# Attention, mixture of experts and a maximum network: taking the inverse of a unit's softmax sums one unit later on VectorE

## The edit

The inverse of a unit's sums is no longer issued behind the last turn of that unit. It is issued one unit later, between the two additions of the first scores that the following unit makes ahead for the unit after it. The last two units are inverted at the end. The two instructions and their waits stay the same.

```diff
-            def add_bias(it, u, s):
+            def add_bias(it, u, s, between=None):
...
                 for b, slot, count, _ in score_tiles(it, u, s):
                     dve.wait_ge(scored[slot], count + 1)
                     freed = turned_before(it, u, s, b)
                     if freed is not None:
                         dve.wait_ge(turned, freed)
 
+                    if b == 1 and between:
+                        invert(*between)
                     dve.sem_inc(bias_begun)
                     nc.vector.tensor_tensor_reduce(
...
             def head(it, first, last):
                 for u in range(2):
+                    before = None if first and u == 0 else (it, 0) if u else (it - 1, 1)
                     for s in range(STEPS):
                         if not (last and u == 1 and s == COMB):
-                            add_bias(*after(it, u, s))
+                            add_bias(*after(it, u, s), before if s == COMB else None)
                         turn(it, u, s)
-                    invert(it, u)
+                if last:
+                    invert(it, 0)
+                    invert(it, 1)
```

## The computation

```python
scores = scale * np.matmul(q, k.transpose(0, 1, 3, 2))
...
h = np.maximum(x @ w1 + b1, 0.0)          # x from the distance of two positions
bias = h @ w2
scores = scores + bias.transpose(2, 0, 1)[None, :, :, :]
scores = scores - np.max(scores, axis=-1, keepdims=True)
attn = np.exp(scores)
attn = attn / (np.sum(attn, axis=-1, keepdims=True) + 1e-09)
return np.matmul(attn, v).astype(np.float32)
```

## The kernel as it stood

| what | value |
|---|---|
| time, median of 3 | 953.8 us (953.51 to 958.79) |
| span of the profiled execution | 954.3 us |
| TensorE matmul, busy | 902.6 us, 95% |
| VectorE, busy | 536.2 us, 56% |
| ScalarE, busy | 341.5 us, 36% |
| GpSimd, busy | 329.9 us, 35% |
| additions L772 | 144, busy 104.5 us, mean 752 ns |
| turns L784 | 144, busy 104.1 us, mean 757 ns |

### Its profile

The page is one execution under the profiler, slowest core; times in us unless marked ns, Lnnn a source line. Parts: engine busy times, 40 slices in busy tenths (PEclk is TensorE's granted clock), DMA queues, the critical chain, the costliest instruction groups (busy, mean ns, idle before and its releaser), DMA issues.

```text
span 954.3 us, 25052 instructions
## 1 busy us (share of the span) xinstructions
PE 902.6 (95%) x9803; PEld 775.3 (81%) x9803; DVE 536.2 (56%) x1008; ACT 341.5 (36%) x750; POOL 329.9 (35%) x346
## 2 busy tenths in 40 slices
PE   6978899999997889999999999999999999999998
PEld 3457677777876668888888888889999999999997
DVE  7986879999994854444444764443524232333231
ACT  6975667777775424320001340343110101111100
POOL 0237564334322478750001780785420202010100
PEclk9987999999999899999999999999999999999999
DMA  4789667787765876550001571564110202000001
GB/s 144 273 239 284 179 186 208 205 223 199 203 139 184 275 251 205 176 169 17 23 23 38 175 211 41 155 186 146 45 56 1 67 1 67 1 34 1 34 1 34
DMA packets 71611, 121.59 MB, mean 127 GB/s; under 512 B 26648, under 2 KB 30888, under 8 KB 69496
## 3 DMA queue, kind: packets, MB, share of 16 engines
q1 hardware_dynamic: 47336, 74.50, 27.1%
q10 hardware_dynamic: 18784, 30.56, 10.8%
q0 software_dynamic: 5424, 15.58, 5.1%
HBM read 93.71 MB, written 26.90 MB: 126 GB/s over the span
## 4 chain that ended last, share of the span: by engine, by line
PE 76%; DVE 11%; issue 6%; POOL 2%; ACT 2%; DMA 2%; DVEq 1%; ACTq 0%; SPq 0%; POOLq 0%
PE moe_banks L1560 24%; PE moe_banks L1481 13%; PE moe_banks L1515 13%; PE moe_banks L1577 8%; DVE hid L153 5%; PE o_ps L675 4%; PE s_ps L637 3%; DVE probs L772 3%; DVE pT L784 2%; PE s_ps L687 2%; PE moe_banks L1499 2%; PE s_ps L654 2%; POOL slots L1289 2%; PE s_ps L629 1%; PE moe_banks L1463 1%
## 5 line engine op out<-in xcount | busy, mean ns | idle before, releaser
L1289 POOL TENSOR_TENSOR slots<-x_tok,slots 128x512 fp32r<-128x512 f32 (+1 forms) x116 | 140.8, 1251 | 154.0 <-ACT slots L1380 153.8
L1560 PE MATMUL moe_banks<-yT,slots 128*128 128x384 f32 x1080 | 193.1, 334 | 0.0
L1560 PEld LDWEIGHTS moe_banks<-yT,slots 128*128 128x128 f32 x1080 | 188.0, 188 | 0.5
L1380 ACT CAST slots<-x_tok 128x512 fp32r<-128x512 f32 (+1 forms) x116 | 67.6, 602 | 249.6 <-PE moe_banks L1481 126.2
L1481 PE MATMUL moe_banks<-slots,xT 128*128 x600 | 144.9, 397 | 0.8 <-issue 0.8
L1515 PE MATMUL moe_banks<-slots,hT 128*128 x600 | 140.4, 390 | 2.1 <-issue 1.5
L1515 PEld LDWEIGHTS moe_banks<-slots,hT 128*128 128x128 f32 x600 | 112.5, 188 | 26.1 <-issue 2.8
L1481 PEld LDWEIGHTS moe_banks<-slots,xT 128*128 128x128 f32 x600 | 112.0, 190 | 24.4 <-issue 1.5
L826 ACT ACTIVATE probs<-probs,negmax 128x576 f32<-128x576 f32 x144 | 110.9, 770 | 40.5 <-DVE negmax L772 39.4
L772 DVE CUSTOM_DVE_ANT_0 probs<-s_ps,bias 128x576 f32<-128x576 f32 x144 | 104.5, 752 | 28.8 <-PE s_ps L637 13.6
L675 PE MATMUL o_ps<-pT,v_raw 32*64 32x160 f32 (+1 forms) x4608 | 100.2, 301 | 5.6 <-issue 3.4
(11 more groups left out here) (179 smaller groups left out, 1086.0 us busy)
## 6 DMA issues: line engine op xcount, KB each, us to landing
x_tok<-in_moe_w ACTq DMA_DIRECT2D x96, 256.0 KB
v_raw<-in_v SPq DMA_DIRECT2D x64, 288.0 KB, 5.5
bias_table<-staged SPq DMA_DIRECT2D x36, 296.0 KB, 3.1
bias<-bias_table SPq DMA_DIRECT2D x32, 288.0 KB, 6.1
result_rows<-y SPq DMA_DIRECT2D x25, 256.0 KB, 2.0
q_raw<-in_q SPq DMA_DIRECT2D x16, 320.0 KB, 4.1
k_raw<-in_k SPq DMA_DIRECT2D x16, 288.0 KB, 3.2
x_tok<-in_moe_w ACTq DMA_DIRECT2D x24, 192.0 KB
```

Of the source, the lines that this page charges most:

```text
L1289: nc.gpsimd.tensor_tensor(rest, raw(n, rows), near.bitcast(F32), ALU.subtract).then_inc(part_done(e, part)[0], 1)
L1380: nc.scalar.copy(near, raw(n, rows)).then_inc(near_done, 1)
L1560: last = nc.tensor.matmul(u_ps[m], final_weight(far, slots, m, d, a, f), yT[:, c, d, :], start=(d == 0 and k == 0), stop=(d == KD - 1 and ...
```

## Timing with the edit

Change in run time: +0.70%.

The changed kernel took 960.15 us, the kernel before 953.78 us on the same chip (medians of 22 runs each). The ratio of the times is 1.0070 with a 95% interval of 1.0051 to 1.0089: by this ratio 6.7 us slower, from 4.9 to 8.5.

What follows compares the result with a forecast made beforehand. In attention, one chain through three engines was taken to set a unit's pace. Seven inverses inside an iteration (+2.8 us) and seven at the loop's turn (+0.7) gave +3.5 us: 957.3 us, between 953.6 and 960.8.

Steps and rivals of the forecast that it cites:

- this step: Between the two additions of the next unit's first scores: the moved inverse delays the second addition by about 0.4 us.
- The loop's turn: VectorE's 0.65 us wait at the loop's turn: about 0.31 us follow from inverse and branch; 0.3 gained at each of 7.
- The sum: Over 14 inverses in attention: 7 inside an iteration, +2.8 us; 7 at the loop's turn, +0.7; together +3.5 us.
- the price of one inverse: On VectorE in attention: 0.13 + 0.22 us and their gaps, some 0.4 us for each inverse moved between the additions.
- The strongest way to another result: Inverse starts during the 0.49 us wait for second scores, and the loop's turn gains 0.3 us seven times: 951.7 us.
- its price of nothing: ScalarE's exponential waits for the inverse and starts about 0.9 us later; priced at nothing because ScalarE still waits elsewhere.

## Afterwards

### Why the prediction had the direction and half of the size

The forecast was 957.3 us, 3.5 us slower, between 953.6 and 960.8; the kernel took 960.15 us, near the upper end, and the difference is 6.7 us (4.9 to 8.5).

The main cause of the slowdown is that the inverse was moved out of a wait and onto the chain that sets the pace of attention. Behind the last turn it ran while VectorE had to wait for the next scores anyway. Between the two additions it delays the second one, and with it the next scores on TensorE: the second addition started 1.77 us and 1.66 us after its scores, at alternate ends of units, instead of 1.33. The forecast was 0.4 us for this step; it measured 0.44 and 0.33. The loop's turn (the end of an iteration, a unit end with the loop's branch in it), which the inverse had lengthened, gave back 0.26 us (2.41 to 2.15 us from one addition to the next), forecast at 0.3. Two units of the loop went from 27.80 to 28.41 us, where 0.5 us were forecast and 0.61 measured. From head 1's second unit to the end of attention this comes to 3.4 us: two traces of the changed kernel took 171.56 and 170.28 us, which leaves 169.3 in both without the stall told next, against 165.9 before. The sum had counted the turn's gain at seven ends, where this stretch shows it at five and not at the loop's last one (2.05 us before, 2.06 after).

The step that failed is the price of one inverse: the sum took about 0.4 us for each of the 14, from durations of 0.13 + 0.22 us. At the ends of the first units of heads 1 and 2 the small addition in it took 1.20 us: GpSimd had just begun an instruction of 1.27 us on the weights, and that addition ended when GpSimd's instruction did (142.10 against 142.08). Both traces of the changed kernel show it at the same two places. It is the kernel's own timing: GpSimd goes from scaling the output rows straight to the weights, and the inverse now comes at that moment. In head 2 the stall cost about 1.0 us, and in both traces TensorE's granted clock fell to about half behind one of the two stalls; where that was head 2's, it cost another 1.25 us. With a reciprocal in place of the small addition, which was left out, both stalls were gone and the ratio fell from 1.0070 (1.0051 to 1.0089) to 1.0026 (1.0004 to 1.0048). Of the 6.7 us the stretch from head 1's second unit on shows 4.3 to 5.7 in the two traces; the first stall lies ahead of it. That this stall makes up the rest was not measured, because the units there also wait for loads that vary.

The strongest way to another result, that the inverse would run in the 0.5 us before the second scores arrive, was rightly held to be shut, but for half of the reason. The inverse did stand behind the wait for the scores. Moved ahead of that wait, it still did not fit: the small addition started at once and then lasted 0.62 us, until GpSimd's scaling of the output rows ended, and the second addition came 1.77 us after its scores as before the move (ratio 1.0037). Only both edits together, ahead of the wait and with a reciprocal in place of the small addition, brought the wait back to 1.34 us, two units to 27.60 us, and the time to 0.9986 (0.9963 to 1.0009) of the kernel before. So place and GpSimd together account for the loss, and with either edit alone the whole cost per unit stays (28.42 and 28.48 us for two units). The run with both has no gain that its interval clears; of the 2.1 us that this way to another result expected from seven turns of the loop, the two units show 0.20 us per turn, and the stretch 1.0 us (165.9 to 164.9).

That ScalarE's exponential would wait for the later inverse was right; its price of nothing was slightly too low. It waited 1.11 us, ScalarE's copies of the output came later behind it, TensorE waited 0.24 us for them, and in every second unit the next addition came 0.08 us later. The pair of units then adds up: 0.44 + 0.33 + 0.08 - 0.26 = 0.59 of the 0.61 us.

The Trainium skill, "SBUF — State Buffer", section "Who interferes with whom", states that VectorE and GpSimd share a pair of SBUF ports, that a tensor_scalar can take it in a two-port mode, and that the one that comes second is blocked until the first has finished. The traces agree where GpSimd came clearly first: the small addition, a tensor_scalar, took 1.20 us beside a 1.27 us instruction that had started 0.09 us or more ahead of it, and 0.62 us up to the end of a 1.16 us one. Where GpSimd's recorded start lay only 0.04 to 0.05 us ahead, in the two traces of the kernel before, it took 0.13 us five times and 1.26 us once. A reciprocal took 0.21 us beside such an instruction on the weights that had started 0.08 us ahead of it, and 0.21 us in the midst of a scaling that lasted from 200.92 to 202.07 (it started at 201.47).

### What to carry to other kernels

An instruction that sits in a wait costs nothing there, and about its length where another engine waits for what comes behind it (here 0.33 to 0.44 us); before moving one, look at what ends the wait at both places. In a wait on VectorE, look also at what GpSimd does in it: here a small addition of 0.13 us lasted until GpSimd's instruction ended, 0.62 and 1.20 us, so its duration elsewhere in the trace was no price. Measure such a change over a stretch that repeats (here to 0.1 us in two traces of the kernel before) and not over the span, whose later stages scattered from 657.1 to 663.1 us.

### What was not expected of the hardware

- A small addition on 128x9 elements took 0.13 us in the kernel before, and 0.62 to 1.20 us where it lasted until GpSimd's instruction ended; a reciprocal of the same size took 0.21 us beside that instruction as elsewhere. The kernel before is close to this too: three of its inverses come 0.04 to 0.05 us behind the start of an instruction on the weights, and in its second trace the small addition at the end of head 1's first unit took 1.26 us, where the first trace had 0.13.
- TensorE was idle for 1.53 to 1.54 us behind each of the four stalls, two in each trace of the changed kernel. Behind one of the two in each trace the granted clock then fell to its lower level, 0.50 of full speed or 1.2 GHz, and matmuls that take 1.06 us took 1.76 and 1.80; it was back at full speed some 4 us and 7 us later. Behind the other two the same matmuls took 1.06 us. Like waits had different ends, so the stall's price differs from trace to trace.
